# Attention, dense MLP and a two-of-eight mixture of experts on one core: the last 512 tokens of the MLP in two halves, layer 2 two tiles behind layer 1, entry re-timed

## Chip, cores and metric

The kernel runs on one core of a Trainium2 chip. The metric is the device time of one execution in microseconds. Engines are named as in the profile: PE is TensorE, DVE VectorE, ACT ScalarE, POOL GpSimd, SP SyncE.

## What is computed

Three layers in a row, all in fp32 for 1536 tokens (2 batches of 768) and width 512. The heads are 2 x 8 of dimension 64.

```python
# attention with buckets: a query sees the keys whose 6 sign bits under proj equal its own
mask   = q_bucket[..., :, None] == k_bucket[..., None, :]
scores = np.where(mask, scale * q @ k.T, -1e9); scores -= scores.max(-1, keepdims=True)
x = (np.exp(scores) / (np.exp(scores).sum(-1, keepdims=True) + 1e-9)) @ v      # -> [1536, 512]
# dense MLP, 512 -> 2048 -> 512
h = x @ w_in
g = np.where(h >= 1, h, np.where(h <= -1, 0.0, (h + 1) ** 2 / 4))
x = g @ w_out
# mixture: top 2 of 8 experts, each 512 -> 1024 -> 512
noisy = x @ w_gate + np.log1p(np.exp(x @ w_noise)) * noise
out[mask] += top2_w[mask, k, None] * (np.maximum(x[mask] @ w1[e], 0.0) @ w2[e])
```

## The kernel before

Every engine has its own program, written out by hand, and semaphores tie them together. To keep fp32 accuracy at the speed of the single-pass format, each product of two fp32 operands is three matmuls: high x high, low x high, high x low. The high part is a copy in the rounded format, the low part what the copy lost.

**Attention.** 96 steps g (16 heads of 6 key tiles). In a step PE computes `scores_T` of step g + 1, one or two rows of `scores` (`score_rows`, ten steps ahead; DVE's `row_max` reads them), and `values` of step g - 1. The function `due(g, ahead, *early)` says at which step a head's preparation stands: `raw_T` (transposes q and k), `bits` (the product with proj, in two column parts x = 0 and 1), on DVE `masks` (x = 0 queries, x = 1 keys), `q_lo`, `k_lo`, `row_shift`. `masks` of a head must be made before that head's `scores`. `evict` on ACT moves a finished head's output out of PSUM, and the first `values` of the next head waits for it. `warm(n)` issues n transposes of the identity that nobody reads.

**Dense layers.** The tokens go in three chunks of 512 (`NCH`), each of four token tiles (`CH`) of 128. For each of 16 slices f of the hidden width, m = 16 ch + f, `layer1(m)` is 12 matmuls of 512 columns into one of two PSUM banks. The slice then runs through a ring of operations: ACT `over` (relu(h - 1)), DVE `clamp_h`, ACT `quad` (square), POOL `glue(m)` (their sum, the gate), ACT `gT_hi`, DVE `gT_lo`. `layer2(m)` is 12 matmuls, four token tiles of 512 output columns each. PE issues `layer1(m)`, then `layer2(m - 1)`. For the first eight slices of the first chunk the weights of layer 2 are still on their way: SP loads raw pieces (`load_out_weights`), POOL loads the high parts and subtracts (`out_weights_lo`), and after the eighth POOL normalizes the last head (`normalize`), for which the row sums take a way over DRAM: DVE `invert`, SP `store_rr` and `spread_rr`.

**Routing.** When a chunk's layer 2 is done, `y_copy` moves it to SBUF (ACT two tiles, DVE two), `r_T` transposes, ACT `r_copy`, `r_logits`, ACT `softplus`, DVE `choose`, `one_hots`, PE `ranks`, DVE `positions`, and POOL `scatter` writes each token's row twice into a DRAM table ordered by expert. This is spread over the slices of the next chunk; for the last chunk it stands behind everything. There DVE first does `first_rest`, the low part of the first quarter of expert 0's weights, and then the choice. The loads of expert 0 are released by the last `layer1` (SP, POOL). DVE then makes the tables of blocks, PE runs 60 transposes (`WARM`), and ACT loads the first block's rows when all scatters have landed.

**Experts.** 27 blocks of 128 rows, then a gather and the weighted sum.

## Time and profile before

| | us |
|---|---|
| runs (3) | 985.12, 985.26, 989.69; median 985.26 |
| the profiled execution | 987.01 |
| its span, first to last instruction | 985.2 |
| attention | 0 to 294.45 |
| dense layers | 294.45 to 585.66 |
| routing of the last chunk | 585.66 to 615.81 |
| expert blocks | 615.81 to 941 |
| gather, weighted sum, store | 941 to 985.2 |
| PE busy | 906.4 (92%) |
| DVE, ACT, POOL busy | 363.2, 339.2, 367.7 (34 to 37%) |
| PE's share of the chain that ended last | 83% |

A profile is of one execution. A row of the table of stretches has its bounds, its length, then for each engine its busy time and number of instructions, then PEclk, the granted clock of TensorE as a share of 2.4 GHz (0.50 is 1.2 GHz), the busy share of the DMA engines, and GB/s. A row of the timeline has its start, its duration, engine, line, operation, output and inputs, count, and in brackets how long the engine had been idle and what released it. The record of a matmul is longer than its share of a stream, since matmuls are pipelined: the distance of two starts is what counts.

### The profile page before, as it was taken

What the parts mean: (1) busy time and instruction counts of PE and PEld (TensorE: products, weight loads), DVE (VectorE), ACT (ScalarE), POOL (GpSimd) and SP (SyncE); (2) the same over time, 40 slices, a digit from 0 to 9 for tenths busy, and PEclk for the clock granted to TensorE, in tenths of its full rate; (3) what the DMA queues carried; (4) which work ended last, traced back from release to release, by engine and by line L of the source; (5) the groups of instructions that cost most, each with busy time, mean ns of one, the idle gap of its engine ahead of it and who ended that gap; (6) DMA issues with size and microseconds to landing.
All of it is one profiled execution on the core that took longest, in us unless ns stands there. A gap on an engine that the chain in (4) does not pass through costs nothing.

```text
span 985.2 us, 12884 instructions
## 1 busy us (share of the span) xinstructions
PE 906.4 (92%) x4172; PEld 712.4 (72%) x4173; DVE 363.2 (37%) x618; ACT 339.2 (34%) x511; POOL 367.7 (37%) x265
## 2 busy tenths in 40 slices
PE   6989999999998899999999984999999999999960
PEld 4656666666666778887888764888888888888850
DVE  5656766676601223223322324222222222222234
ACT  3445555565443334433443330222222222222210
POOL 2113323310124642223522346730350656865554
PEclk8899999999999899999999996999999999999995
DMA  4225454422116899995100078931652959796657
GB/s 97 70 66 149 113 129 121 115 57 49 41 25 206 249 291 291 291 290 151 65 1 1 37 239 263 311 100 43 218 208 68 356 213 358 256 351 223 211 161 264
DMA packets 161710, 166.17 MB, mean 169 GB/s; under 512 B 47908, under 2 KB 117124, under 8 KB 161672
## 3 DMA queue, kind: packets, MB, share of 16 engines
q1 hardware_dynamic: 132856, 96.27, 32.8%
q0 software_dynamic: 19968, 54.53, 17.7%
q10 hardware_dynamic: 8848, 14.88, 4.4%
q8 instruction: 22, 0.36, 0.2%
q14 instruction: 16, 0.13, 0.0%
HBM read 110.45 MB, written 51.95 MB: 165 GB/s over the span
## 4 chain that ended last, share of the span: by engine, by line
PE 83%; POOL 5%; issue 4%; ACT 3%; DMA 3%; DVE 2%; POOLq 0%; SPq 0%; ACTq 0%; DVEq 0%
PE ps_scores L1408 15%; PE ps_po L1432 15%; PE ps_po L1245 13%; PE ps_scores L1233 6%; PE ps_scores L1301 4%; PE ps_scores L1303 4%; PE ps_scores L1302 4%; PE ps_ab L1286 4%; PE ps_ab L1287 4%; PE ps_ab L1288 4%; PE ps_scores L1217 3%; PE ps_scores L1417 3%; PE ps_ab L1200 2%; PE ps_po L1395 1%; ACT o_sums L783 1%
## 5 line engine op out<-in xcount | busy, mean ns | idle before, releaser
L581 POOL TENSOR_TENSOR w_lo<-w_raw,w_hi 128x2048 fp32r<-128x2048 f32 (+1 forms) x47 | 180.6, 3846 | 153.9 <-DMA w_hi<-in_moe_w_dram 48.3
L1245 PE MATMUL ps_po<-probs,v_sums 128*128 128x258 f32 (+1 forms) x384 | 143.1, 496 | 5.7 <-ACT o_sums L783 5.7
L634 POOL TENSOR_TENSOR h_gate<-h_quad,h_over 128x512 f32<-128x512 f32 x48 | 61.7, 1286 | 166.8 <-ACT h_quad L812 166.4
L945 DVE TENSOR_REDUCE row_max<-ps_scores 128x1 f32<-128x768 f32 x96 | 91.6, 957 | 77.3 <-PE ps_scores L1217 76.7
L771 ACT ACTIVATE probs<-ps_scores 128x768 f32<-128x768 f32 x96 | 77.8, 810 | 97.7 <-PE ps_scores L1233 97.7
L1245 PEld LDWEIGHTS ps_po<-probs,v_sums 128*128 128x128 f32 x384 | 66.8, 192 | 60.7 <-issue 56.8
L1154 DVE TENSOR_SCALAR h_relu<-ps_scores 128x512 f32<-128x512 f32 x27 | 18.7, 691 | 243.5 <-PE ps_scores L1408 243.5
L613 POOL TENSOR_TENSOR X_T<-o_sums,row_rinv 64x512 f32<-64x512 f32 (+1 forms) x32 | 34.0, 1082 | 159.0 <-DMA row_rinv<-rr_dram 158.8
L1301 PE MATMUL ps_scores<-w_hi,gT_hi 128*128 128x512 f32 x192 | 78.0, 406 | 10.3 <-DVE gT_lo L1001 10.3
L1432 PE MATMUL ps_po<-w_hi,h_T_hi 128*128 x216 | 87.2, 404 | 0.0
L1408 PE MATMUL ps_scores<-w_hi,x_T_hi 128*128 x216 | 84.9, 393 | 1.6 <-DVE x_T_lo L1149 1.6
L1408 PE MATMUL ps_scores<-w_lo,x_T_hi 128*128 x216 | 84.7, 392 | 0.0
L1408 PE MATMUL ps_scores<-w_hi,x_T_lo 128*128 x216 | 84.7, 392 | 0.0
L1432 PE MATMUL ps_po<-w_lo,h_T_hi 128*128 x216 | 84.5, 391 | 0.0
L1001 DVE TENSOR_TENSOR gT_lo<-h_gate,gT_hi 128x512 fp32r<-128x512 f32 x48 | 33.2, 692 | 137.0 <-ACT gT_hi L815 137.0
L1303 PE MATMUL ps_scores<-w_hi,gT_lo 128*128 128x512 f32 x192 | 76.4, 398 | 0.0
L1302 PE MATMUL ps_scores<-w_lo,gT_hi 128*128 128x512 f32 x192 | 76.4, 398 | 0.0
L1286 PE MATMUL ps_ab<-mlp_xT_hi,w_hi 128*128 128x512 f32 x192 | 75.1, 391 | 0.0
L1287 PE MATMUL ps_ab<-mlp_xT_lo,w_hi 128*128 128x512 f32 x192 | 74.9, 390 | 0.0
L1288 PE MATMUL ps_ab<-mlp_xT_hi,w_lo 128*128 128x512 f32 x192 | 74.7, 389 | 0.0
L1233 PE MATMUL ps_scores<-op_a 77*128 77x512 f32 x192 | 68.9, 440 | 5.1 <-DVE op_b L937 4.2
L997 DVE TENSOR_SCALAR h_clamped<-ps_ab 128x512 f32<-128x512 f32 x48 | 33.2, 691 | 75.0 <-ACT h_over L810 73.9
(170 smaller groups left out, 1497.2 us busy)
## 6 DMA issues: line engine op xcount, KB each, us to landing
w_raw<-in_moe_w_dram SPq DMA_DIRECT2D x32, 1024.0 KB, 7.4
w_hi<-in_moe_w_dram POOLq DMA_DIRECT2D x32, 1024.0 KB, 8.0
rows_dram<-zero_row SPq DMA_DIRECT2D x1, 26624.0 KB, 96.3
done_dram<-zero_row SPq DMA_DIRECT2D x1, 7936.0 KB, 123.4
x_rows<-rows_dram ACTq DMA_DIRECT2D x29, 256.0 KB, 4.4
done_dram<-y_rows ACTq DMA_DIRECT2D x27, 256.0 KB, 2.8
w_hi<-in_moe_w_in_dram POOLq DMA_DIRECT2D x8, 512.0 KB, 4.5
w_raw<-in_moe_w_in_dram SPq DMA_DIRECT2D x8, 512.0 KB, 3.8
```

What stands on the lines that cost most here:

```text
L581: return pool.tensor_tensor(w_lo[:, slot, bass.ds(at, n)], w_raw[:, slot, bass.ds(at, n)], w_hi[:, slot, bass.ds(at, n)].bitcast(F32), ALU ...
L945: dve.reduce_max(mx[:, h % 2, t:t + 1], s_bank(s), AX_X).then_inc(s_max_made, 1)
L1233: ins = pe.matmul(ps_st[:, at:end], op[0:rows, n % (4 if op is A else 2), QT + c, :], half_op(op, n, rows, 0)[:, at:end], start=(op is A), ...
L1245: ins = pe.matmul(ps_po[:, at:end], VS[:, n % 2, c, :], Pf[:, g % 3, at:end], start=(c == 0), stop=(c == QT - 1))
L1286: pe.matmul(h[:, :], win_h[:, kc, fs], xTh[:, ch % 2, kc, :], start=(kc == 0), stop=False)
L1287: pe.matmul(h[:, :], win_h[:, kc, fs], xTl[:, ch % 2, kc, :], start=False, stop=False)
L1288: ins = pe.matmul(h[:, :], win_l[:, kc, fs], xTh[:, ch % 2, kc, :], start=False, stop=(kc == KC - 1))
L1301: pe.matmul(y, gTh[:, m % 2, xs], wout_h[:, f, :], start=(f == 0), stop=False)
L1302: pe.matmul(y, gTh[:, m % 2, xs], wout_l[:, f, :], start=False, stop=False)
L1303: ins = pe.matmul(y, gTl[:, m % 2, xs], wout_h[:, f, :], start=False, stop=(f == NF - 1))
L1408: ins = pe.matmul(ps_s[:, c * BANK:(c + 1) * BANK], x[:, kc, :], w[:, bass.ds(at + (kc * FE + c * BANK), BANK)], start=(kc == 0 and w is h ...
L1432: ins = pe.matmul(ps_o[:, :], x[:, fc, :], w[:, bass.ds(at + (W1N + fc * DM), DM)], start=(fc == 0 and x is hTh and w is hi), stop=(fc == ...
```

## The change

- The last chunk becomes two phases of 256 tokens (`TILES` = 4, 4, 2, 2): layer 1 has 256 columns there, layer 2 two token tiles, in different PSUM banks for the two phases (`Y_BANK`). The first half's routing is spread over the second half's slices; only two tiles are routed behind everything.
- PE issues `layer2(m - 2)` behind `layer1(m)` instead of `layer2(m - 1)`, and copies, transposes and routing steps move by one slice.
- The last phase's output tiles are copied one by one, each as soon as its last matmul is done (`s_end_done`).
- At the entry of the dense layers `invert` of the last head stands at slice 0 instead of 2, and SP's loads of w_out stand partly ahead of the store and the spread of the row sums.
- In the attention, `warm(24)` ahead of the first `scores_T`; `masks` of head 3 earlier; `scores` of step 8 behind `values`; `bits(h, 0)` ahead of `values` for all heads.
- POOL issues the scatters of one phase spread over slices 11 to 15, at most two per slice.

```diff
+    FIRST_T = [CH * c for c in range(NCH)] + [NT - CH // 2]
+    TILES = [b - a for a, b in zip(FIRST_T, FIRST_T[1:] + [NT])]
+    NPH = len(TILES)
+    X_PART = [(c, 0) for c in range(NCH)] + [(NCH - 1, BANK // 2)]
+    Y_BANK = [0] * NCH + [CH // 2]
...
-        F_SOFTPLUS, F_RANK, F_XT = 6, 9, 11
+        F_SOFTPLUS, F_RANK, F_XT = 7, 10, 11
...
             sp.wait_ge(s_pv_done, STEPS)
-            load_out_weights(LATE)
+            for i in range(LATE, LATE + 3):
+                load_out_weights(i)
             store_rr(HEADS - 1)
+            for i in range(LATE + 3, HALF0 - 1):
+                load_out_weights(i)
             spread_rr(HEADS - 1)
-            for i in range(LATE + 1, HALF0):
-                load_out_weights(i)
+            load_out_weights(HALF0 - 1)
...
-            pool.wait_ge(s_h_ready, NCH * NF)
+            pool.wait_ge(s_h_ready, NPH * NF)
             expert_hi(0, 0)
             expert_hi(0, 1)
-            pool.wait_ge(s_l2_done, NCH * NF)
+            pool.wait_ge(s_end_done, TILES[-1])
...
+                if g == 7:
+                    masks(3, 0)
                 if len(rows) > 1:
                     row_max(rows[1])
+                if g == 7:
+                    masks(3, 1)
...
-                    if m == 2:
+                    if m == 0:
                         invert(HEADS - 1)
...
-                if rows:
+                if rows and g != 8:
                     scores(rows[0])
+                if (h := due(g, 17, 12, 10, 12, 14)) is not None:
+                    bits(h, 0)
                 if 0 <= g - 1 < STEPS:
                     values(g - 1)
+                if g == 8:
+                    scores(rows[0])
...
+                if g == QT - 1 - LEAD:
+                    warm(24)
...
-                if m >= 1:
-                    layer2(m - 1)
-            layer2(NCH * NF - 1)
+                if m >= 2:
+                    layer2(m - 2)
+            layer2(NPH * NF - 2)
+            layer2(NPH * NF - 1)
...
-            for x in range(CH - 1):
-                r_T(END + x)
-            r_logits(END)
-            r_T(NT - 1)
-            for x in range(1, CH):
-                r_logits(END + x)
-            ranks(NCH - 1)
+            for t in range(FIRST_T[-1], NT):
+                r_T(t)
+            for t in range(FIRST_T[-1], NT):
+                r_logits(t)
+            ranks(NPH - 1)
```

VectorE at steps 6 to 9 of the attention, before (L945 row maximum, L950 and L955 row shift, L921 masks):

```order
21 L945 TENSOR_REDUCE row_max<-ps_scores 128x1 x3
22 L950 SCALAR_TENSOR_TENSOR row_shift<-row_max 128x6
23 L955 STREAM_TRANSPOSE row_shift_T<-row_shift 32x32 x4
24 L921 TENSOR_SCALAR op_a<-ps_ab,c_q 12x768
25 L921 TENSOR_SCALAR op_a<-ps_ab,c_k 12x768
26 L945 TENSOR_REDUCE row_max<-ps_scores 128x1
```

and after (L973, L978 and L983, L949):

```order
21 L973 TENSOR_REDUCE row_max<-ps_scores 128x1 x2
22 L949 TENSOR_SCALAR op_a<-ps_ab,c_q 12x768
23 L973 TENSOR_REDUCE row_max<-ps_scores 128x1
24 L949 TENSOR_SCALAR op_a<-ps_ab,c_k 12x768
25 L978 SCALAR_TENSOR_TENSOR row_shift<-row_max 128x6
26 L983 STREAM_TRANSPOSE row_shift_T<-row_shift 32x32 x4
```

The masks moved ahead of the last row maximum and of the row shift.

TensorE at the first step of a head in the middle of the attention, before (L1217 scores, L1245 values, L1200 bits, L1233 scores_T):

```order
560 L1217 MATMUL ps_scores<-op_a 128x256
561 L1245 MATMUL ps_po<-probs,v_sums 128x512
562 L1245 MATMUL ps_po<-probs,v_sums 128x258
563 L1200 MATMUL ps_ab<-raw_T,proj_x 76x512
564 L1233 MATMUL ps_scores<-op_a 128x512
```

and after (L1255, L1283, L1238, L1271):

```order
561 L1255 MATMUL ps_scores<-op_a 128x256
562 L1238 MATMUL ps_ab<-raw_T,proj_x 76x512
563 L1283 MATMUL ps_po<-probs,v_sums 128x512
564 L1283 MATMUL ps_po<-probs,v_sums 128x258
565 L1271 MATMUL ps_scores<-op_a 128x512
```

The product for the bits moved from behind the values to before them.

TensorE behind the last layer 2 slice, before (L1320 transposes, L1332 logits, L1341 and L1345 ranks):

```order
1998 L1320 MATMUL ps_po<-ident,X_53 128x128 x4
1999 L1320 MATMUL ps_ab<-ident,X_53 128x128 x8
2000 L1332 MATMUL ps_po<-w_gate_noise,x_T_end 128x16 x4
2001 L1320 MATMUL ps_po<-ident,X_53 128x128 x4
2002 L1332 MATMUL ps_po<-w_gate_noise,x_T_end 128x16 x12
2003 L1341 MATMUL ps_po<-chosen,before 128x32
```

and after (L1368, L1381, L1391):

```order
2198 L1368 MATMUL ps_po<-ident,X_53 128x128 x4
2199 L1368 MATMUL ps_ab<-ident,X_53 128x128 x4
2200 L1381 MATMUL ps_po<-w_gate_noise,x_T_end 128x16 x8
2201 L1391 MATMUL ps_po<-chosen,before 128x16
```

Half of the transposes and of the logits moved into the second half's slices.

## Rows read from the trace of the kernel before

**Rows 1.** Table of stretches; PE's busy time comes first, PEclk behind POOL's.

```profile
20.99:33.27 12.28, 10.33 (x30) 7.19 (x31) 5.15 (x6) 2.43 (x3) 0.00 (x0) 0.54 0.08 17
52.92:59.62 6.70, 3.14 (x8) 1.79 (x7) 4.50 (x10) 0.81 (x1) 0.00 (x0) 0.75 0.25 79
294.45:358.33 63.88, 55.82 (x231) 44.99 (x230) 12.97 (x20) 21.00 (x32) 36.09 (x26) 0.95 0.80 237
358.33:578.75 220.42, 218.51 (x1021) 181.08 (x1019) 65.27 (x136) 87.61 (x138) 65.38 (x54) 1.00 0.50 146
578.75:585.66 6.91, 4.63 (x13) 3.24 (x12) 0.69 (x1) 0.62 (x1) 2.33 (x3) 0.75 1.07 372
585.66:615.81 30.15, 16.30 (x136) 15.37 (x137) 14.50 (x70) 4.45 (x10) 17.74 (x12) 0.72 0.86 288
```

**Rows 2.** Chain that ended last, 575 to 640: start, us, what.

```profile
576.08 0.70 ACT h_over L810
...
579.63 0.63 ACT gT_hi L815
...
581.03 0.50 PE ps_scores L1301
...
630.30 5.44 PE ps_scores L1408 x24
```

**Rows 3.** Timeline of PE, two waits in the attention.

```profile
20.99 0.98 PE L1233 MATMUL ps_scores<-op_a 77*128 77x512 f32 x2 [4.19 <-DVE op_b L937]
...
56.64 0.98 PE L1217 MATMUL ps_scores<-op_a 76*128 76x512 f32 x2 [3.56 <-DVE op_a L921]
```

**Rows 4.** Table of stretches, 60 transposes at the tail.

```profile
602.00:604.00 2.00, 2.00 (x10) 2.00 (x11) 1.79 (x11) 0.00 (x0) 1.39 (x3) 0.50 1.03 397
606.00:608.00 2.00, 2.00 (x21) 2.00 (x20) 0.00 (x0) 0.00 (x0) 1.67 (x3) 1.00 1.00 408
```

**Rows 5.** Timeline of DVE ahead of 56.64.

```profile
52.42 0.96 DVE L945 TENSOR_REDUCE row_max<-ps_scores 128x1 f32<-128x768 f32 x1 [0.71 <-PE ps_scores L1217]
...
55.53 1.01 DVE L921 TENSOR_SCALAR op_a<-ps_ab,c_k 12x768 fp32r<-12x768 f32 x1
```

**Rows 6.** Waits of PE, 84 to 295: us in total, times, longest.

```profile
PE ps_po L1245 <- ACT o_sums L783: 5.7, 13, 0.8
```

**Rows 7.** Timeline of SP and POOL, dense entry.

```profile
312.27 3.34 SPq L454 DMA_DIRECT2D w_raw<-in_moe_w_out_dram  x6
...
318.18 2.36 POOL L581 TENSOR_TENSOR w_lo<-w_raw,w_hi 128x1024 fp32r<-128x1024 f32 x1 [5.48 <-DMA w_raw<-in_moe_w_out_dram]
```

**Rows 8.** Groups of POOL by form: us in all, ns of one.

```profile
L613 POOL TENSOR_TENSOR X_T<-o_sums,row_rinv 64x512 f32<-64x512 f32 x16 | 21.5, 1346 | 74.7 <-DMA row_rinv<-rr_dram 74.7
L613 POOL TENSOR_TENSOR X_T<-o_sums,row_rinv 64x256 f32<-64x256 f32 x16 | 13.1, 818 | 84.3 <-DMA row_rinv<-rr_dram 84.2
```

**Rows 9.** Timeline of PE, 512 and 256 columns, then values.

```profile
273.44 0.52 PE L1233 MATMUL ps_scores<-op_b 128*128 128x512 f32 x2
273.79 1.46 PE L1245 MATMUL ps_po<-probs,v_sums 128*128 128x512 f32 x4
```

**Rows 10.** Waits of PE, 295 to 586.

```profile
PE ps_po L1341 <- DVE chosen L1037: 1.9, 2, 1.0
```

**Rows 11.** Timeline of the tail, DVE, ACT, POOL.

```profile
586.89 2.28 DVE L1076 TENSOR_TENSOR w_lo<-w_raw,w_hi 128x2048 fp32r<-128x2048 f32 x1
...
592.83 0.20 ACT L833 ACTIVATE r_exp<-ps_po 128x32 f32<-128x32 f32 x1 [2.22 <-PE ps_po L1332]
...
597.41 1.03 POOL L642 DMA_INDIRECT rows_dram<-X,pos  x1 [9.96 <-DVE pos L1052]
```

**Rows 12.** Instructions on w_hi, POOL's load at 579.55 and its landing.

```profile
L668 POOL DMA_DIRECT2D w_hi<-in_moe_w_dram x1: 767/767/767, 579.5 to 579.5; - x1
...
DMA to landing us min/median/max: 6.7/6.7/6.7
```

220 lines of the change are left out of this document (124 added, 96 removed).

## The prediction

> **What bounds the kernel now.** I first read the list of groups and the chain of waits: TensorE holds the chain for 83% of the span, so the time is TensorE's work plus the places where it stands still. Then I cut the span at those places with the table of stretches [rows 1]. It has six rows that matter here. Times are of the profiled execution (span 985.2 us, execution 987.01 us, so 1.8 us lie around the span; the three unprofiled runs have a median of 985.26 us, 1.75 us below the profiled one). Each stretch tells how much of it TensorE wasted: 20.99 to 33.27 runs at a granted clock of 0.54, nearly all at 1.2 GHz; 52.92 to 59.62 is a stall with half clock behind it; 294.45 to 358.33 is the entry of the dense layers; 358.33 to 578.75 is their dense middle; 578.75 to 585.66 is the last half-tile; 585.66 to 615.81 is the routing of the last chunk, in which nothing useful is left for TensorE. The stages of the experts and of the mixing come after 615.81 and the change does not touch them.
>
> A unit for all that follows: 24 matmuls of 512 columns at full clock stand in the chain with 5.44 us [rows 2]. So one tile of layer 1 (a slice m, 12 matmuls) is 2.72 us, one of layer 2 too, and a step of both 5.44.
>
> **1. Attention, the first wait.** TensorE stands idle for 4.19 us before the first scores_T at 20.99 [rows 3], and then runs at half clock until 33 [rows 1]. The change puts 24 transposes of the identity there. At full clock 21 such transposes start in 2.00 us [rows 4], so 24 take about 2.4 us and fit into the 4.19: they cost nothing if they end before 20.99, which waits for VectorE anyhow. What they may buy is the clock. Of the 12.28 us stretch 10.33 are busy; at 2.4 GHz these would be some 5.6, at most 4.75 saved, but the row maxima of VectorE between two score tiles do not shrink. Followed tile by tile I get 8.8 us for the stretch: **3.5 saved**, bounds 0 (the 1.8 us of idle time that stay suffice to lose the clock) and 4.75. I take 3.5, because the same rows show that transposes alone raise the clock: 0.50 at 602 to 604, 1.00 at 606 to 608, with nothing but transposes on TensorE [rows 4].
>
> The Trainium skill, "TensorE: Matmul & The Clock Gate", section "Part 4: PE-mode transpose", says that transposes in that mode do not count as TensorE activity for the clock. By that rule this term would be 0 instead of 3.5; the rows named before it contradict the rule.
>
> **2. Attention, masks of the fourth head.** scores(18) waits for its masks until 56.64, idle 3.56 us; VectorE makes them behind two row maxima and a row shift (row maximum 52.42, masks to 56.54) [rows 3, 5]. Afterwards masks(3, 0) stand between the two row maxima and masks(3, 1) right behind the second: with 1.01 each and a row maximum of 0.96 VectorE ends the second mask at about 54.8. And the values of step 8 now run in that wait, where TensorE has reached 52.92. So the tile that starts at 59.62 starts at about 55.25: 4.4 saved. The row shift, moved past the masks, delays the next row maximum by 0.7 and TensorE with it. **3.7 saved**, bounds 2 (the masks only) and 4.4.
>
> **3. Attention, every head.** At a head's first value product TensorE waits 0.41 for the eviction of the head before, 13 times, 5.7 in all [rows 6]. bits(h, 0), 512 columns in full fp32, so far behind these values, now stands before them, and it lasts longer than the wait. It exists for the heads up to 15, so the last three of the 13 waits, the longest among them (0.8), have no bits left to fill them. I give these three 1.6 and the other ten the rest: **4.1 saved**, bounds 3 and 5.
>
> **4. Dense layers, entry.** Up to 358.33 TensorE did ten tiles of layer 1 and nine of layer 2: 19 x 2.72 = 51.7 of 63.88 [rows 1], so 12.2 are lost. Three causes, all in the trace: layer 2 of tile 0 waits for its gate; at tile 3 GpSimd waits 5.48 us for a raw piece of w_out, which SyncE issues only at 312.27 because it stands behind the store of the row sums, released by VectorE's invert at tile 2 [rows 7]; then half clock; then the normalize step of GpSimd before tile 8. Afterwards invert comes at tile 0, three pieces are issued ahead of the store, and layer 2 runs two tiles behind, which gives each gate 5.44 us more. GpSimd's own loop in this phase is a glue of 1.3 (its like takes 1.346 [rows 8]), 1.4 until the low gate is ready (579.63 to 581.03 [rows 2]) and the subtraction of a piece, 2.36 [rows 7]: 5.1 per tile, below 5.44, so it does not fall behind TensorE; the slack of two tiles also covers the 2.3 of normalize. **11.9 saved** (0.3 stays for the start), bounds 7 (one stall stays) and 12.2. What is late next is nothing until the first routing.
>
> **5. Dense layers, last chunk in halves.** Layer 2 keeps its columns. Layer 1 becomes 384 matmuls of 256 columns for 192 of 512. The trace has pairs of 512 and 256 columns: such a pair starts at 273.44 and the next work at 273.79 [rows 9], 0.35 for both, so 0.1235 for the 256. 384 x 0.1235 = 47.4 against 16 x 2.72 = 43.5: **+3.9**, bounds 0 (half of 0.2267 each) and 8 (twice the excess of 0.0102 over that half, since one pair of starts tells it no better).
>
> The Trainium skill, same page, section "Back-to-back issue gap", has 262 cycles for 256 columns, which is 0.109 us; by that the term would be -1.6 and not +3.9. The pair in the trace shows 0.1235.
>
> The routing of the first half moves onto TensorE's path. Middle: 220.42 us [rows 1] hold 76 tiles, 206.7, and two routings, 13.7; one is 6.85, of which 0.95 is the wait for VectorE's choice (1.9 in two) [rows 10]. Two tiles of four and their ranks: **+3.3**. In steps of 2.8 us instead of 5.44 VectorE has less time for the choice. I put the wait at 2.6 in the first half and 2.1 in the second, against 0.95 before, and about 1 more for the smaller copies: **+4.8**, bounds 2 and 8. GpSimd has two scatters beside a glue in four of these steps, about 3.3 against 2.8, which the lag of two tiles hides, and which costs up to 2 if it does not (within the bounds).
>
> **6. The last tile.** 6.91 [rows 1] become 2.72 plus a wait of about 0.5: the chain from layer 1's end to layer 2 is 4.95 at 512 columns [rows 2]; at 256 it is about 3.0, and two more half tiles, 2.72, cover it instead of 2.72 before a chain of 4.95. **3.7 saved**, bounds 2 and 4. Sum of 4 to 6: 11.9 + 3.7 - 3.9 - 3.3 - 4.8 = 3.6.
>
> **7. The tail.** Call the end of the last layer 2 tile T (585.66 before). Before: routing scalars at T + 7.2, first scatter T + 11.75, seven more every 1.3 us [rows 11], first expert matmul T + 30.15 [rows 1]. Afterwards there are two tiles: softplus can start at T + 3.3. But first_rest stands on VectorE before the choice, and it needs the first w_hi quarter, which took 6.7 us to land from 579.55 [rows 12]. Its release is the end of the last layer 1, which was T - 9.6 and is T - 4.6 now, and GpSimd's glue precedes it: issue T - 2.3, landing T + 4.4 to 5, first_rest of 2.28 us [rows 11] ends at T + 7.3. So **a new wait takes the place of the removed one**. Choice to positions is 3.3 for two tiles: positions at T + 10.6, four scatters of 1.29 instead of eight, the last at T + 14.7. Tables take 4.8 as before, to T + 15.4, and 60 warm-up transposes 8.6 (5.7 at the one and 11.4 at the other rate of [rows 4], half of each), to T + 24. The rows, behind w_hi in the same queue, are scattered by about T + 19 and loaded by T + 23.5. Both end together, then 2.2 to the first expert matmul: T + 26. That is 4 less than 30.15, and since TensorE comes straight from its transposes, the first block's layer (7.4 us at mixed clock) should be near 5.44: **6 saved**, bounds 2 and 9.
>
> **Sum.** 3.5 + 3.7 + 4.1 + 3.6 + 6.0 = 20.9. On the span: 985.2 - 20.9 = 964.3, on the profiled execution 987.01 - 20.9 = 966.1; on the median, which the forecast is for: 985.26 - 20.9 = 964.4 us.
>
> **The rivals.**
> (a) The clock stays low after the first wait, whether by the 1.8 us of idle time that remain or because transposes do not hold it there: term 1 is lost, 985.26 - 17.4 = 967.9. For it: everything ahead of 20.99 is short work with gaps. Against it: transposes alone raise the clock in the tail [rows 4]. This is also what the rule of the Trainium skill quoted under term 1 would give.
> (b) The tail is bound by transfers: 8.4 MB of weights now start 5 us later relative to T. If the rows wait for them until T + 24, the tail gains nothing: about 970.
> (c) The entry stays bound by the pieces of w_out (the move does not do what it says): with a stall of the old size left, 8 us more, 972; with (a) as well, 975.
> (d) Slower: the ring of a half tile, ScalarE over, VectorE clamp, ScalarE quad, GpSimd glue, ScalarE gate. At 512 columns it goes from 576.08 to 579.63 plus 0.52, 4.07 us [rows 2]; there it hides behind 5.44. If halving the width saves nothing, 32 half tiles last 4.07 instead of 2.84: +39, 1004 us. It decides as soon as the ring exceeds 2.84, and the kernel is slower than before from 2.84 + 20.9 / 32 = 3.5 us on. Against it: GpSimd's same operation takes 818 ns for 256 columns and 1346 for 512 [rows 8], a factor of 0.61, which makes the ring 2.5.
>
> **Chances.** Forecast 0.55; (a) 0.2; (b) 0.1; (c) 0.09; (d) 0.03; the rest, 0.03, for a sum better than forecast. The likeliest case's own range is 960 to 968; (a), (b) and part of (c) carry the upper end, the bounds of terms 5 and 7 the lower: 957 to 974. A measurement of this kernel tells about 0.5%, 5 us, from no change, so faster means below 980.3: 0.94; within: 0.03; slower: 0.03.
>
> **What the profile afterwards would show.** Term 1: a granted clock near 1 in the 12 us behind the first scores_T, which still starts at 21. Term 2: no idle time above 1 us near 53. Term 3: the wait of the values for the eviction falls from 13 to about 3. Term 4: no wait of layer 2 for the low gate before the last tile. Term 5: half steps of 2.84, waits of the ranks of 2 to 3 us. Term 7: VectorE's choice starts right behind first_rest at T + 7, not at T + 3.5; first expert matmul at T + 26. I am wrong if half steps take above 3 us, or if the first expert matmul comes after T + 29.

## The result and the profile after

The changed kernel takes 977.23 us (median of 4 runs, 976.34 to 978.15) against 986.67 before (median of 4 runs, 985.12 to 989.69). The ratio is 0.9901, with a 95% interval of 0.9872 to 0.9930. The kernel became faster by about 1%, half of what was forecast, and the time lies above the forecast range of 957 to 974. The profiled span fell from 985.2 to 974.6 us, by 10.6 where the sum had 20.9.

From the page of the kernel after: the span, the busy time of PE and DVE, and the shares of the chain that ended last.

```profile
span 974.6 us, 13550 instructions
PE 906.1 (93%) x4398; PEld 724.2 (74%) x4399; DVE 382.0 (39%) x662; ACT 349.2 (36%) x561; POOL 369.4 (38%) x281
PE 83%; DVE 6%; POOL 4%; issue 3%; DMA 2%; ACT 1%; POOLq 0%; SPq 0%; ACTq 0%; DVEq 0%
```

PE's share of the chain is the same 83% as before, but DVE's went from 2% to 6%, while POOL's, ACT's and DMA's fell by one or two points each. DVE is also busy for 382.0 us instead of 363.2, though the change gives it hardly more to compute. Those are the first two signs of what went wrong.

The table of stretches of the kernel after answers to [rows 1]. The first stretch is the one behind the first scores_T, the second the eighth step of the attention, the third the dense layers up to the first routing, then the first half of the last chunk with its entry, the second half, and the tail:

```profile
20.86:33.04 12.18, 10.23 (x31) 7.28 (x31) 5.47 (x6) 2.43 (x3) 0.00 (x0) 0.58 0.08 17
52.51:57.27 4.76, 4.25 (x19) 2.59 (x17) 4.39 (x7) 2.53 (x4) 0.00 (x0) 1.00 0.15 31
286.46:379.20 92.74, 92.74 (x410) 76.70 (x409) 25.82 (x40) 38.24 (x59) 45.20 (x34) 1.00 0.95 273
462.13:520.02 57.89, 55.35 (x358) 50.11 (x357) 16.88 (x57) 24.41 (x55) 18.37 (x23) 0.97 0.08 28
520.02:575.30 55.28, 51.84 (x335) 45.96 (x333) 17.21 (x54) 25.08 (x57) 19.42 (x25) 1.00 0.14 46
575.30:606.43 31.13, 13.78 (x113) 12.95 (x113) 26.47 (x63) 2.37 (x6) 20.15 (x11) 0.67 0.92 320
```

The third row is the entry as it was meant: PE is busy for all of its 92.74 us, and 34 tiles of 2.72 are 92.5. The first row has hardly changed (12.28 at 0.54 before, 12.18 at 0.58 now). The last row is the surprise: the tail, which routes two tiles instead of four, is 31.13 us long, not 26, and in it VectorE is busy for 26.47 us instead of 14.50.

For the comparison the span is cut at starts of matmuls that both traces have. The tail is counted here from the start of the last matmul of layer 2 (585.17 before, 574.93 after) to the first expert matmul (615.81, 606.43).

| stretch | before | after | saved | forecast |
|---|---|---|---|---|
| up to the 4th tile of scores_T (op_b part) | 33.71 | 33.47 | 0.2 | 3.5 |
| 4th to 7th tile | 8.30 | 10.33 | -2.0 | 0 |
| 7th to 11th tile (masks) | 18.20 | 13.82 | 4.4 | 3.7 |
| 11th tile to the first layer 1 (bits) | 234.27 | 228.84 | 5.4 | 4.1 |
| dense layers | 290.69 | 288.47 | 2.2 | 3.6 |
| tail | 30.64 | 31.50 | -0.9 | 4 |
| blocks, gather, store | 369.4 | 368.2 | 1.2 | 2 |
| sum | 985.2 | 974.6 | 10.6 | 20.9 |

The 6.0 of term 7 stand in two rows: some 4 for the tail, some 2 for the first block's layer, which was to run at full clock. That layer took 7.28 us before and 7.08 after (615.81 to 623.09, 606.43 to 613.51); the other 1.0 of the row stands in no step that was looked at. So two terms brought next to nothing, the clock (0.2 of 3.5) and the tail, and a loss of 2.0 came that was in no term.

The chain of waits of the kernel after, 565 to 612, shows the tail (start, us, what):

```profile
572.65 6.10 DMA w_hi<-in_moe_w_dram
578.84 2.29 DVE w_lo L1114
...
588.91 5.11 DVE tab_hend L1153
...
595.37 4.01 DVE r_rank L1164
...
600.41 4.50 DVE mix L1176
...
605.60 0.70 DVE x_T_lo L1187
606.43 5.64 PE ps_scores L1455 x17
```

Three short steps of VectorE last 5.11, 4.01 and 4.50 us. They work on 8 to 24 elements per partition. GpSimd's timeline in the kernel after says what stands beside them:

```profile
588.49 0.97 POOL L654 DMA_INDIRECT rows_dram<-X,pos  x1 [0.30 <-issue]
589.48 4.50 POOL L594 TENSOR_TENSOR w_lo<-w_raw,w_hi 128x2048 fp32r<-128x2048 f32 x1
594.67 4.65 POOL L594 TENSOR_TENSOR w_lo<-w_raw,w_hi 128x2048 fp32r<-128x2048 f32 x1 [0.69 <-DMA w_raw<-in_moe_w_dram]
600.35 4.53 POOL L594 TENSOR_TENSOR w_lo<-w_raw,w_hi 128x2048 fp32r<-128x2048 f32 x1 [1.02 <-DMA w_raw<-in_moe_w_dram]
```

The subtractions end at 593.98, 599.32 and 604.88; VectorE's three steps end at 594.02, 599.38 and 604.91. Each time VectorE stands still until GpSimd is through. Before, GpSimd was busy with eight scatters until 607.46, and by then VectorE had finished this bookkeeping (its last step ends at 605.27). DVE and POOL before:

```profile
601.70 0.16 DVE L1115 TENSOR_SCALAR tab_hend<-r_sums 128x8 int32<-128x8 f32 x1
...
607.48 13.52 POOL L581 TENSOR_TENSOR w_lo<-w_raw,w_hi 128x2048 fp32r<-128x2048 f32 x3
```

With four scatters the subtractions moved forward, into the bookkeeping.

The same happens once in the attention of the kernel after (timeline of all engines):

```profile
39.96 2.35 POOL L594 TENSOR_TENSOR w_lo<-w_raw,w_hi 128x1024 fp32r<-128x1024 f32 x1 [33.07 <-DMA w_raw<-in_moe_w_in_dram]
...
41.03 2.09 DVE L965 TENSOR_TENSOR op_b<-raw_T,op_b 64x768 fp32r<-64x768 f32 x1
...
43.38 0.59 PE L1271 MATMUL ps_scores<-op_a 77*128 77x512 f32 x2 [2.05 <-DVE op_b L965]
```

k_lo (L965), 0.95 us before, takes 2.09, and PE waits 2.05 for it. Before, the same two met as well, but in the other order, and GpSimd was the one that lasted longer, 2.91 instead of 2.35:

```profile
40.38 0.95 DVE L937 TENSOR_TENSOR op_b<-raw_T,op_b 64x768 fp32r<-64x768 f32 x1
...
40.67 2.91 POOL L581 TENSOR_TENSOR w_lo<-w_raw,w_hi 128x1024 fp32r<-128x1024 f32 x1 [33.75 <-DMA w_raw<-in_moe_w_in_dram]
```

The trace of the kernel before had shown the other direction too. Three times in its attention a row_shift of 0.17 us lasts 1.85 to 2.30 beside a subtraction and ends with it, for example:

```profile
107.67 1.91 DVE L950 SCALAR_TENSOR_TENSOR row_shift<-row_max 128x6 fp32r<-128x6 f32 x1
...
107.21 2.35 POOL L581 TENSOR_TENSOR w_lo<-w_raw,w_hi 128x1024 fp32r<-128x1024 f32 x1 [4.03 <-DMA w_hi<-in_moe_w_in_dram]
```

PE hardly waited for it there, and the prediction did not look at it.

In the dense part PE waits for four things in the kernel after; these are the two longest (us in total, times, longest), the others are 0.5 and 0.4 us for copies:

```profile
PE ps_po L1391 <- DVE chosen L1073: 5.5, 3, 2.5
PE ps_scores L1346 <- DVE gT_lo L1035: 0.5, 1, 0.5
```

and the wait of the values for the eviction, which answers to [rows 6]:

```profile
PE ps_po L1283 <- ACT o_sums L798: 1.6, 3, 0.8
```

### The profile page after: what moved, and what is told of

Read it like the earlier page. It is cut to its first block, busy times and chain, and to the rows that moved or that the text cites. A ratio compares the mean times of both kernels' runs of the same rounds, so it can differ in the third digit from the quotient of the medians.

```text
span 974.6 us, 13550 instructions
## 1 busy us (share of the span) xinstructions
PE 906.1 (93%) x4398; PEld 724.2 (74%) x4399; DVE 382.0 (39%) x662; ACT 349.2 (36%) x561; POOL 369.4 (38%) x281
## 4 chain that ended last, share of the span: by engine, by line
PE 83%; DVE 6%; POOL 4%; issue 3%; DMA 2%; ACT 1%; POOLq 0%; SPq 0%; ACTq 0%; DVEq 0%
PE ps_scores L1455 15%; PE ps_po L1479 15%; PE ps_po L1283 12%; PE ps_scores L1271 7%; PE ps_ab L1332 4%; PE ps_ab L1333 4%; PE ps_ab L1331 4%; PE ps_scores L1346 4%; PE ps_scores L1348 4%; PE ps_scores L1347 4%; PE ps_scores L1255 4%; PE ps_scores L1464 3%; PE ps_ab L1238 2%; POOL h_gate L647 1%; PE ps_ab L1229 1%
## 5 line engine op out<-in xcount | busy, mean ns | idle before, releaser
L1283 PE MATMUL ps_po<-probs,v_sums 128*128 128x258 f32 (+1 forms) x384 | 141.2, 491 | 1.6 <-ACT o_sums L798 1.6
L647 POOL TENSOR_TENSOR h_gate<-h_quad,h_over 128x512 f32<-128x512 f32 (+1 forms) x64 | 64.7, 1010 | 165.2 <-ACT h_quad L828 164.7
L973 DVE TENSOR_REDUCE row_max<-ps_scores 128x1 f32<-128x768 f32 x96 | 91.5, 955 | 69.1 <-PE ps_scores L1255 68.7
L1283 PEld LDWEIGHTS ps_po<-probs,v_sums 128*128 128x128 f32 x384 | 67.4, 191 | 60.2 <-issue 55.0
L1035 DVE TENSOR_TENSOR gT_lo<-h_gate,gT_hi 128x512 fp32r<-128x512 f32 (+1 forms) x64 | 35.8, 559 | 159.0 <-ACT gT_hi L834 158.9
L1331 PE MATMUL ps_ab<-mlp_xT_hi,w_hi 128*128 128x512 f32 (+1 forms) x256 | 86.6, 338 | 0.0
L1332 PE MATMUL ps_ab<-mlp_xT_lo,w_hi 128*128 128x512 f32 (+1 forms) x256 | 86.5, 338 | 0.0
L1333 PE MATMUL ps_ab<-mlp_xT_hi,w_lo 128*128 128x512 f32 (+1 forms) x256 | 86.4, 338 | 0.0
L1271 PE MATMUL ps_scores<-op_a 77*128 77x512 f32 x192 | 65.9, 425 | 4.5 <-DVE op_b L965 3.6
L834 ACT CAST gT_hi<-h_gate 128x512 fp32r<-128x512 f32 (+1 forms) x64 | 32.9, 514 | 86.5 <-POOL h_gate L647 67.8
```

What stands on the lines that cost most here:

```text
L973: dve.reduce_max(mx[:, h % 2, t:t + 1], s_bank(s), AX_X).then_inc(s_max_made, 1)
L1271: ins = pe.matmul(ps_st[:, at:end], op[0:rows, n % (4 if op is A else 2), QT + c, :], half_op(op, n, rows, 0)[:, at:end], start=(op is A), ...
L1283: ins = pe.matmul(ps_po[:, at:end], VS[:, n % 2, c, :], Pf[:, g % 3, at:end], start=(c == 0), stop=(c == QT - 1))
L1331: pe.matmul(h, win_h[:, kc, fs], xTh[:, part % 2, kc, xs], start=(kc == 0), stop=False)
L1332: pe.matmul(h, win_h[:, kc, fs], xTl[:, part % 2, kc, xs], start=False, stop=False)
L1333: ins = pe.matmul(h, win_l[:, kc, fs], xTh[:, part % 2, kc, xs], start=False, stop=(kc == KC - 1))
```

## The experiments

Fifteen kernels were run. The start of the attention differs from run to run (the first scores_T came at 20.7 to 24.2 us), so the comparison goes by stretches of the profiles. Tiles are those of scores_T; "blocks" runs from the first relu of an expert block to the end of PE's work. Each ratio is to the kernel before as measured beside that run: its median went from 986.67 to 991.34 us over the series, so ratios can be compared and times of different rows can't. Where a kernel was executed once, its time stands in place of a ratio.

| kernel | tiles 1-4 | 4-7 | 7-11 | 11-last | dense | tail | blocks | ratio to before |
|---|---|---|---|---|---|---|---|---|
| before | 11.94 | 8.30 | 18.20 | 230.2 | 290.7 | 30.6 | 332.0 | 1 |
| changed | 12.19 | 10.33 | 13.82 | 224.8 | 288.5 | 31.5 | 331.8 | 0.9901 |
| e1 | 10.69 | 10.85 | 15.23 | 224.8 | 288.5 | 31.6 | 332.1 | 0.9874 |
| e2 | 10.62 | 10.97 | 15.25 | 224.6 | 288.5 | 27.1 | 332.0 | 0.9840 |
| e3 | 11.09 | 10.37 | 15.24 | 225.7 | 288.4 | 31.6 | 332.2 | 979.23 us |
| e4 | 8.61 | 10.73 | 13.80 | 225.3 | 288.4 | 30.1 | 331.8 | 969.65 us |
| e5 | 10.69 | 8.30 | 13.64 | 231.0 | 289.9 | 31.8 | 331.3 | 981.43 us |
| e6 | 10.80 | 10.58 | 15.56 | 226.4 | 288.5 | 31.5 | 331.8 | 977.77 us |
| e7 | 10.63 | 10.46 | 15.23 | 224.6 | 274.8 | 32.5 | 331.3 | 0.9753 |
| e8 | 12.04 | 9.19 | 13.81 | 224.9 | 288.5 | 31.6 | 331.7 | 974.41 us |
| e9 | 11.82 | 10.54 | 13.81 | 224.6 | 290.9 | 31.8 | 332.2 | 978.24 us |
| b_half | 8.57 | 9.20 | 13.81 | 225.3 | 289.8 | 31.8 | 343.0 | 0.9936 |
| b_half_w_hi_first | 8.57 | 9.20 | 13.80 | 224.8 | 287.0 | 29.2 | 341.1 | 976.71 us |
| b_full | 8.59 | 9.20 | 13.81 | 224.6 | 274.8 | 37.3 | 342.6 | 0.9856 |
| c_full | 8.58 | 8.30 | 13.65 | 224.9 | 274.8 | 33.9 | 332.1 | 0.9686 |
| c_full_w_hi_first | 8.58 | 8.30 | 13.65 | 224.8 | 274.8 | 32.8 | 331.7 | 0.9666 |
| c_half | 8.57 | 8.31 | 13.64 | 225.6 | 288.4 | 28.4 | 332.4 | 0.9773 |

**e1: GpSimd's subtractions wait for the tables.**

```diff
             pool.wait_ge(s_first_lo, 1)
+            pool.wait_ge(s_routed, 1)
             expert_rest(0, 1).then_inc(s_w1_ready, 1)
```

> The changed kernel, but GpSimd starts its first subtraction of expert weights (quarter 1 of expert 0) only when VectorE's block tables are done. In the changed kernel two VectorE steps of the routing tail last as long as a GpSimd subtraction beside them: tab_hend 5.19 us (588.83 to 594.02) beside a subtraction that ends at 593.98, where the same step took 0.16 before. Theory A, the two engines exclude each other: tab_hend is 0.16 again, the tables end near 588.9 instead of 594.1, the 60 transposes run from there for about 9.3 us, and the first expert matmul comes at about 601 instead of 606.4; 5 us less in all, ratio to the kernel before about 0.985. Theory B, VectorE waits there for something of its own (a transfer, a semaphore): the tables still end near 594, the subtraction starts after them, and the time is the same or up to 5 us longer.

Ratio 0.9874 (0.9839 to 0.9909), within noise of the changed kernel's 0.9901. VectorE's timeline of e1, from tab_hend on:

```profile
590.14 0.16 DVE L1154 TENSOR_SCALAR tab_hend<-r_sums 128x8 int32<-128x8 f32 x1
...
590.87 4.68 DVE L1163 TENSOR_TENSOR r_match<-r_match,r_done_row 128x192 f32<-128x192 f32 x1
...
596.66 4.49 DVE L1172 TENSOR_TENSOR r_first_low<-r_done_rows 128x12 f32<-128x12 f32 x1
...
601.74 4.51 DVE L1180 TENSOR_TENSOR r_mix_pick<-mix,r_first_low 128x12 f32<-128x12 f32 x1
```

tab_hend is 0.16 again, and the tables end 4.8 us earlier against the last layer 2: theory A on the exclusion holds. Its forecast for the time does not: the standstill went to other steps, and the x_T_lo on which the first expert matmul waits (606.74) stands behind all of them in VectorE's program. The step that is hit is the one that stands there when a subtraction begins; three are hit either way, as GpSimd has three subtractions.

One thing e1 leaves open. In the seven kernels with the changed tail tab_hend begins 0.65 us before the subtraction (588.83 against 589.48), beside the last scatter. In e1 it stands at the same place beside that scatter and is not held. So it is the subtraction behind the scatter that holds it, but why the trace shows the subtraction as the later one isn't shown; spans on POOL are rough.

**e2: the low part of the first weight quarter behind the tables.**

```diff
-            dve.wait_ge(raw_in[0][0], 16)
-            dve.wait_ge(hi_in[0][0], 16)
-            first_rest(0, QUARTER).then_inc(s_first_lo, 1)
             choose(NPH - 1)
...
             dve.tensor_scalar(tab_end[:], ends, 1.0, None, ALU.add).then_inc(s_routed, 1)
+            dve.wait_ge(raw_in[0][0], 16)
+            dve.wait_ge(hi_in[0][0], 16)
+            first_rest(0, QUARTER).then_inc(s_first_lo, 1)
```

> The changed kernel, but VectorE's subtraction of the first weight quarter (2.28 us, with its wait for the transfer) stands behind the block tables instead of ahead of the choice; GpSimd's first subtraction waits for it as before, so it can no longer run beside the tables. Theory A (exclusion of the two engines, and the subtraction in front of the choice as a wait of about 2 us): the choice starts at about 579.2 instead of 581.0, the tables end at about 587 instead of 594.1, the first expert matmul comes at about 599 instead of 606.4: 7 us less in all. Theory B (the exclusion is none, only the order counts): tables end at about 592, 2 us less in all. Rival C (the tail is bound by the transfers of the weights): first expert matmul not before 604.

Ratio 0.9840 (0.9805 to 0.9876). The choice starts 1.9 us and the tables end 6.9 us earlier, as expected; the tail is 4.4 shorter, not 7. The edit takes away two things at once, the subtraction ahead of the choice and the one beside the tables, and the 4.4 are for both. On ACT and PE of e2 one sees what bounds it then:

```profile
599.37 0.38 ACTq L895 DMA_DIRECT2D x_rows<-rows_dram  x1
...
605.73 0.79 PE L1455 MATMUL ps_scores<-w_hi,x_T_hi 128*128 x1 [3.20 <-DVE x_T_lo L1187]
```

The load of the first rows goes out at 599.37 because it waits for the scatters, the last of which was issued at 590.30: 9 us for its landing, against 3.8 before (606.49 to 610.27). Behind that VectorE's mix is hit again (4.25 us from 599.95) and PE waits 3.20 for x_T_lo. The transposes of the rows could not start before 601.88, when the rows had landed, so without that wait the first expert matmul would come a good 1 us earlier and no more. So the transfers (rival b) and the exclusion both stand there, one behind the other.

**e3 and e4: the 24 transposes, and transposes in the gaps behind them.**

```diff
-                if g == QT - 1 - LEAD:
-                    warm(24)
```

> The changed kernel without the 24 transposes ahead of the first scores_T. Theory A (they only put off the fall of the clock from 18.9 to 22.8, and VectorE's and ScalarE's steps between the score tiles hide the rest): the first value product comes 0.8 us later (29.7 instead of 28.9) and the fourth scores_T 0.2 us later (33.7 instead of 33.5); the whole kernel changes by under 0.5 us. Theory B (they are worth what was forecast, 3.5 us): the fourth scores_T comes near 37.

```diff
             for g in range(FIRST_STEP, STEPS + 1):
+                if g == 0:
+                    warm(7)
                 if 0 <= g + 1 < STEPS:
                     scores_T(g + 1)
...
                 if len(rows) > 1:
+                    if g == 0:
+                        warm(9)
                     scores(rows[1])
```

> The changed kernel with 7 more transposes in the gap behind the first scores_T (0.90 us) and 9 more in the gap ahead of the second row of scores (1.05 us), so that TensorE is never idle for long between 21 and 27. Theory A (it is the idle gaps behind the first scores_T that let the clock fall at 22.8, and transposes keep it up): granted clock 1.00 from 20 to 33, the fourth scores_T at about 31 instead of 33.5, 2.5 us less. Theory B (transposes don't count for the clock, or VectorE's row maxima bound the stretch): clock 0.50 from 23 on as now, the fourth scores_T at 33.5 to 35, time the same or up to 1.5 us longer.

Without the transposes tiles 1 to 4 take 11.09 us; with them 10.6 to 12.2 in the eight runs that have them and no more. They are worth nothing that these runs tell. With 16 more in the two gaps the stretch falls to 8.6, and so it does in the six later kernels that have them (8.57 to 8.59), against 10.6 to 12.2 in the ten kernels that don't. Stretches of e4 from 21 on (columns as in [rows 1]), all at a granted clock of 1.00:

```profile
21.00:23.00 2.00, 1.86 (x13) 1.49 (x13) 1.69 (x2) 0.81 (x1) 0.00 (x0) 1.00 0.40 92
23.00:25.00 2.00, 1.94 (x16) 1.61 (x14) 0.96 (x1) 0.81 (x1) 0.00 (x0) 1.00 0.03 8
25.00:27.00 2.00, 1.65 (x7) 1.21 (x8) 0.96 (x1) 0.65 (x1) 0.00 (x0) 1.00 0.00 0
```

In the changed kernel the clock is 1.00 at 20 to 22 and 0.50 from 23 to 32. So the 24 transposes did keep it up, over the 1.56 us of idle time ahead of the first scores_T, and it fell behind the next gap of 0.90 us (0.80 from 22 to 23), before the gap of 1.05. e4 fills both gaps, so it doesn't tell whether the first alone would have done. The term of 3.5 was right for a clock that stays up: 12.2 of the changed kernel's profile minus 8.6 is 3.6, e1's 10.7 minus 8.6 is 2.1.

**e5: the bits back behind the values.**

```diff
                 if rows and g != 8:
                     scores(rows[0])
-                if (h := due(g, 17, 12, 10, 12, 14)) is not None:
-                    bits(h, 0)
                 if 0 <= g - 1 < STEPS:
                     values(g - 1)
...
+                if (h := due(g, 17, 12, 10, 12, 14)) is not None:
+                    bits(h, 0)
                 if (h := due(g, 16, 12, 10, 12, 14)) is not None:
                     bits(h, 1)
```

> The changed kernel with bits(h, 0) back behind the values. Measured between score tiles, since the start of the attention differs between runs by up to 3 us: from the 11th to the last scores_T the kernel before takes 230.2 us, the changed one 224.8. Theory A (the early bits fill the wait for the eviction, 0.66 us for each of ten heads less by this stretch's own steps): 230.2 to 231 again, 13 waits for the eviction. Theory B (something else in the change shortened this stretch): it stays near 225.

The stretch is 231.0 again and the waits for the eviction are 13 times, 5.8 us: the early bits are worth 5.4 to 6.2 there. But tiles 4 to 7 fall from 10.3 to 8.30. Between the tiles 4 and 5 the early bits delay a row maximum by 0.9 us (it starts 3.46 us behind the 4th tile in the changed kernel, 2.57 in e5), and PE with it. And they push k_lo behind GpSimd's subtraction: in e5 k_lo starts first again, by 0.08 us (39.38 against 39.46), takes 0.95, and the subtraction 3.11. e8 takes the two apart.

**e6: the masks back.**

```diff
-                if g == 7:
-                    masks(3, 0)
                 if len(rows) > 1:
                     row_max(rows[1])
-                if g == 7:
-                    masks(3, 1)
...
-                if (h := due(g, 15, 7, 9, 11, 13)) is not None and h != 3:
+                if (h := due(g, 15, 7, 9, 11, 13)) is not None:
                     masks(h, 0)
-                if (h := due(g, 14, 7, 8, 11, 13)) is not None and h != 3:
+                if (h := due(g, 14, 7, 8, 11, 13)) is not None:
                     masks(h, 1)
```

> The changed kernel with the masks of the fourth head back behind the row maxima and the row shift. Theory A: the stall of about 3.5 us ahead of the scores of the fourth head returns, in whole or less what the values of step 8 now fill (1.1): from the 4th to the 11th scores_T 26.5 to 28 us, against 24.2 to 26.2 in the runs of the changed order. Theory B (the stall was the clock or a transfer): it stays at 24 to 26.

The timelines of PE and DVE of e6:

```profile
58.12 0.59 PE L1251 MATMUL ps_scores<-op_a 76*128 76x512 f32 x2 [2.26 <-issue]
...
57.01 1.01 DVE L949 TENSOR_SCALAR op_a<-ps_ab,c_k 12x768 fp32r<-12x768 f32 x1
```

The wait is back with 2.26 us (3.56 less the values that now run in it), where the changed kernel has 0.51, and it ends when the second mask is made (58.02). Tiles 7 to last take 242.0 against 238.6 in the changed kernel and 240.0 in e1: the masks are worth 2.0 to 3.4, and the rest of the 4.4 is left for the values in the gap, by difference. The 4th to 11th tile took 26.1, below the expected 26.5 to 28 and inside what the kernels with the changed order show (24.2 to 26.2), so that row alone decides nothing; the wait does.

**e7: no halves.** `FIRST_T` loses its last entry, `Y_BANK` is zero for all phases, and the tail's transposes go through three banks as before.

```diff
-    FIRST_T = [CH * c for c in range(NCH)] + [NT - CH // 2]
+    FIRST_T = [CH * c for c in range(NCH)]
...
-    Y_BANK = [0] * NCH + [CH // 2]
+    Y_BANK = [0] * NCH
```

> The changed kernel with the last chunk whole again (three phases of four tiles), layer 2 still two tiles behind, and everything in the attention and at the dense entry as changed. Theory A (the halves cost 9.3 us in the dense part, as the two traces have it when the 11.8 of the entry are taken out, and the shorter tail is eaten by VectorE's standstill beside GpSimd's subtractions): dense part 279 to 280 us against 288.7, tail 30 to 31, so 8 to 10 us less than the changed kernel, ratio to the kernel before about 0.98. Theory B (the halves pay for themselves in the tail): time as the changed kernel or longer.

Ratio 0.9753 (0.9712 to 0.9794) against the changed kernel's 0.9901. The dense part is even shorter than expected, 274.79 us:

```profile
289.54:564.33 274.79, 272.88 (x1262) 226.62 (x1260) 78.97 (x158) 109.29 (x172) 103.65 (x82) 1.00 0.61 179
```

96 tiles of 2.72 and two routings of 6.85 are 274.8, so nothing is lost beyond what two routings cost: the wait for the last gate is gone too. It was the second tile of distance that removed it, not the halves to which term 6 gave it. The halves cost 13.7 us in the dense part and shorten the tail by 1.0: 12.7 us less without them.

**e8: the first subtraction behind k_lo.**

```diff
                     pool.wait_ge(win_in[i], 16)
+                    if i == 0:
+                        pool.wait_ge(s_lo_made, 4)
                     rest(0, i * PIECE, PIECE).then_inc(s_win_split, 1)
```

> The changed kernel, but GpSimd's first subtraction of w_in (2.35 us, near 40) waits until VectorE has made k_lo of the second head. In the changed kernel k_lo takes 2.09 to 2.75 us beside that subtraction in every run, and TensorE waits 2.05 to 2.70 for it; before it took 0.95, and GpSimd's subtraction 2.91 instead of 2.35. Theory A (the two engines exclude each other, whoever comes first): k_lo 0.95, TensorE's wait ahead of the 7th scores_T 0.5 to 1.0, 1.2 to 1.7 us less from the 4th to the 11th scores_T than the 25.6 to 26.2 of e1 to e3. Theory B (k_lo waits for ScalarE's copy or the transfer): no change there.

The timeline of e8:

```profile
40.78 0.95 DVE L967 TENSOR_TENSOR op_b<-raw_T,op_b 64x768 fp32r<-64x768 f32 x1
41.76 1.01 DVE L951 TENSOR_SCALAR op_a<-ps_ab,c_k 12x768 fp32r<-12x768 f32 x1
41.92 2.37 POOL L594 TENSOR_TENSOR w_lo<-w_raw,w_hi 128x1024 fp32r<-128x1024 f32 x1 [35.01 <-DVE op_b L967]
```

k_lo is 0.95 again. The masks behind it, which read PSUM, keep their 1.01 beside the whole subtraction: not every step of VectorE is held. Tiles 4 to 7 fall to 9.19, 1.1 below the changed kernel and 1.2 to 1.8 below e1, e2, e3 and e7, and 7 to 11 take 13.8. In those four runs the stall was 2.1 to 2.7 us and tiles 7 to 11 took 15.2; in e1 the granted clock behind the stall was 0.72 from 46 to 50. In the changed kernel's profile the stall was 2.05 and the clock stayed at 1.00, so the other 1.4 us come and go with the clock.

**e9: the dense entry as before, layer 2 still two behind.**

```diff
-            for i in range(LATE, LATE + 3):
-                load_out_weights(i)
+            load_out_weights(LATE)
             store_rr(HEADS - 1)
-            for i in range(LATE + 3, HALF0 - 1):
-                load_out_weights(i)
             spread_rr(HEADS - 1)
-            load_out_weights(HALF0 - 1)
+            for i in range(LATE + 1, HALF0):
+                load_out_weights(i)
...
-                    if m == 0:
+                    if m == 2:
                         invert(HEADS - 1)
```

> The changed kernel with SyncE's order of the w_out pieces and VectorE's invert at the dense entry as they were before; layer 2 stays two slices behind. The dense part is 288.7 us in the changed kernel. Theory A (the stalls of the entry came from both, so two slices of slack alone don't remove the wait for the raw piece): 3 to 8 us of the 11.8 come back, dense part 292 to 296. Theory B (the two slices of slack alone removed them): 288.7 to 289.5.

Dense 290.9, that is 2.5 us more than in the changed kernel. But the 2.5 don't all stand at the entry. The stretches of e9, from the first layer 1 slice to the 17th and from the 33rd to the last matmul of layer 2:

```profile
286.03:369.00 82.97, 82.39 (x362) 67.55 (x361) 22.75 (x36) 34.04 (x53) 42.65 (x32) 1.00 0.90 264
462.78:576.95 114.17, 108.21 (x690) 97.14 (x689) 34.06 (x110) 49.16 (x111) 37.81 (x47) 0.97 0.10 35
```

In the changed kernel the same two take 81.86 and 112.80. The order of the transfers and the place of invert are worth 1.1 us, of which 0.58 is one wait of layer 2 at 338.96, and the other 1.4 are the granted clock, which here falls behind two waits of the ranks instead of one. The distance of two tiles alone is worth 10.8 of the 11.9. Theory B was nearly right: without the 1.4 the dense part would be 289.5.

**The kernels that put it together.** b_half, b_half_w_hi_first and b_full have the gaps filled (e4), the first subtraction late (e8) and the bits of head 1 behind the values. In the tail VectorE makes the low parts of two quarters right behind the tables, and the rest of its bookkeeping stands behind the first block:

```diff
-            expert_rest(0, 1).then_inc(s_w1_ready, 1)
+            pool.wait_ge(s_w1_ready, 1)
             expert_rest(0, 2)
...
             dve.tensor_scalar(tab_end[:], ends, 1.0, None, ALU.add).then_inc(s_routed, 1)
+            for x in range(2):
+                dve.wait_ge(raw_in[0][x], 16)
+                dve.wait_ge(hi_in[0][x], 16)
+                first_rest(x * QUARTER, QUARTER).then_inc((s_first_lo, s_w1_ready)[x], 1)
```

> The changed kernel, halves kept, with everything the runs so far point to. Tail: VectorE makes the choice and the tables first, then the low parts of both first weight quarters (2.28 us each) in GpSimd's place, the rest of its bookkeeping (20 short steps) stands behind the first block; the 60 transposes start before the tables; GpSimd issues the third and fourth weight quarter behind the scatters. Attention: transposes in the gaps, first subtraction behind k_lo, bits of the second head late. Theory A (exclusion of VectorE and GpSimd, then transfers, bound the tail): first expert matmul 19.5 to 21 us behind the last layer 2 instead of 31.3; attention 5 us shorter; span 955 to 958 against 974.6. Theory B (the rows' way through DRAM bounds the tail whatever the order): first expert matmul not before 25, span 961 or more.

> As b_half, but GpSimd issues the third and fourth weight quarter ahead of the scatters, as the changed kernel does. Theory A (the scatters' packets stand behind 2 MB of weights in GpSimd's queue, whose transfers end 18 to 20 us behind the last layer 2): first expert matmul at 24 to 26 instead of about 20. Theory B (the order in that queue doesn't matter): as b_half.

> As b_half, but the last chunk whole again (as in e7), with the 60 transposes behind the tables. Theory A (the halves cost 13.7 us in the dense part and give back at most 10 in the tail once it is mended): dense part 275.0 instead of 288.7, first expert matmul 28 to 30 us behind the last layer 2, 3 to 5 us less in all than b_half, span 951 to 954. Theory B (once the tail is mended the halves pay): longer than b_half.

All three missed what was expected: b_half 0.9936 (0.9906 to 0.9965), b_full 0.9856 (0.9798 to 0.9915), b_half_w_hi_first a span of 974.9 us in its one run. The timeline of b_half (DVE, POOL and PE):

```profile
584.65 4.48 DVE L1116 TENSOR_TENSOR w_lo<-w_raw,w_hi 128x2048 fp32r<-128x2048 f32 x2
...
584.97 5.01 POOL L656 DMA_INDIRECT rows_dram<-X,pos  x1 [0.30 <-issue]
...
615.09 4.45 DVE L1186 TENSOR_SCALAR r_done_row<-r_sums 128x8 f32<-128x8 f32 x1
619.58 5.51 DVE L1187 TENSOR_TENSOR r_match<-iota_e,expert_of 128x192 f32<-128x192 f32 x1
...
634.04 1.12 PE L1472 MATMUL ps_scores<-ident,h_relu 128*128 128x128 f32 x4 [8.81 <-DVE h_relu L1167]
```

Here GpSimd is the one that is held: a scatter that takes 0.97 lasts 5.01, since it begins 0.3 us behind VectorE's two subtractions, 4.48 together, and ends 0.85 behind them. The same in b_full. In e2 and b_half_w_hi_first, where the last scatter began 0.5 us ahead of VectorE's first subtraction, neither is held (0.97 and 2.28). And the bookkeeping behind the first block stalls again, now in front of VectorE's part of the blocks, so the blocks take 11 us more. The order of the queue went against me: with the weights first (b_half_w_hi_first) the tail is 29.2, with the scatters first 31.8, though there the held scatter has its part.

The last three have the gaps filled, the first subtraction late, and the bits of the heads 1 to 3 behind the values. c_full and c_full_w_hi_first have no halves and VectorE's tail as in the change. c_half has the halves, and in its tail VectorE does the choice, the tables and all bookkeeping before the two quarters, and the 60 transposes run ahead of the tables' end. In c_full and c_half GpSimd loads the third and fourth quarter behind the scatters:

```diff
-            expert_hi(0, 2)
-            expert_hi(0, 3)
             for t in range(FIRST_T[-1], NT):
                 for c in range(2):
                     scatter(t, c)
+            expert_hi(0, 2)
+            expert_hi(0, 3)
```

> No halves (as e7), the attention with transposes in the gaps, the first subtraction behind k_lo, and the bits of the heads 1 to 3 behind the values; in the tail VectorE's order is as changed, and only GpSimd's loads of the third and fourth weight quarter stand behind the scatters. Theory A (the rows of the first block are bound by the queue that they share with 2 MB of weights: in e7 they are issued 6.9 us behind the last scatter): the rows' load is issued 3 to 4 us behind the last scatter, the first expert matmul comes 29 to 30.5 us behind the last layer 2 instead of 32.3; 4th to 7th scores_T 8.3 us instead of 9.2; 1 to 2 us less in all than c_full_w_hi_first. Theory B (the later weights only move the wait to the second layer of the first block or into the blocks behind it): tail shorter, but the blocks longer by the same or more, time as c_full_w_hi_first or longer.

> As c_full, but the third and fourth weight quarter ahead of the scatters, as in every kernel before: e7 with the three edits of the attention. Dense part 275.0, tail 32.3, blocks 331.3 as in e7, attention up to the dense part 260 behind the first scores_T instead of 265: e7 less 4 to 6 us, ratio to the kernel before about 0.970.

> The changed kernel with its halves, the attention as c_full, and a tail in which no two-operand step of VectorE stands beside a subtraction or a scatter of GpSimd: choice, tables, the other bookkeeping, then the low parts of the first two weight quarters, all on VectorE; the third and fourth quarter are loaded behind the scatters and subtracted by GpSimd from then on. Theory A (exclusion was what ate the shorter tail, here and in b_half, where a scatter stood still for 4 us beside VectorE's 4.5 us and the bookkeeping for 11 us behind the first block): first expert matmul 21 to 24 us behind the last layer 2, blocks 331 to 332 as in the changed kernel, 8 to 12 us less in all than the changed kernel, but still slower than c_full_w_hi_first or level with it, since the halves cost 13.7 in the dense part. Theory B (the transfers bound it): first expert matmul at 26 or later.

Ratios: c_full 0.9686 (0.9657 to 0.9715), c_full_w_hi_first 0.9666 (0.9646 to 0.9687, median 958.23 us; c_full beside it has 958.62, which is no difference), c_half 0.9773 (0.9757 to 0.9789). ACT's load of the rows and PE's transposes of them in c_full:

```profile
579.90 0.37 ACTq L897 DMA_DIRECT2D x_rows<-rows_dram  x1
586.57 1.12 PE L1454 MATMUL ps_po<-ident,x_rows 128*128 128x128 f32 x4 [7.33 <-DMA x_rows<-rows_dram]
```

and in c_full_w_hi_first:

```profile
582.88 0.37 ACTq L897 DMA_DIRECT2D x_rows<-rows_dram  x1
585.51 1.11 PE L1454 MATMUL ps_po<-ident,x_rows 128*128 128x128 f32 x4 [6.21 <-DMA x_rows<-rows_dram]
```

With the scatters first, they land 4.5 us behind their last issue instead of 8.1 (575.45 to 579.90, 574.78 to 582.88), as expected; but the load of the rows then takes 6.7 us instead of 2.6, beside 2 MB of weights. The wait only moved: the tail is 33.9 us against 32.8, the blocks are level, and theory A on the queue falls. In c_half no step of VectorE is held any more, and the tail is still 28.4: the load goes out at 591.10 and the transposes start at 598.72. Theory B holds there, the transfers bound the tail once the exclusion is gone: PE waits 10.5 us for the rows. And c_half is slower than c_full_w_hi_first, by 11 us of median: in these runs the halves do not pay even with the tail mended.

## Why the prediction was wrong, step by step

- **Term 7, the tail, 6.0: this step failed, and by the most.** T is 575.30 after. Its first part went as written, and a little faster: a new wait for w_hi ahead of the choice (the landing took 6.10), first_rest to T + 5.8 (forecast 7.3), positions at T + 9.0 (10.6), the last scatter issued at T + 13.2 (14.7). The step "Tables take 4.8 as before" was false: they took 9.8, to T + 18.8 (15.4). Behind them the transposes took 9.1 (8.6), VectorE's mix was held once more, and the first expert matmul came at T + 31.1 instead of T + 26, past the T + 29 that the prediction named as the sign of being wrong. I had asked what is late next on PE and in the transfers, and not what GpSimd would do with the time of the four scatters that fell away. It began its subtractions inside VectorE's bookkeeping, and the two exclude each other. e1 shows the exclusion itself, e2 that 4.4 us can be had back (its tail is T + 26.7), c_half that without any held step the transfers hold it at T + 28.0. That is rival (b) as the second bound, not the first. The 2 us for the first block's layer did not come either, 0.2 did.
- **Term 1, the clock, 3.5: failed, as rival (a) had it.** 0.2 was left. Neither of the two reasons given under (a) is the one: the 24 transposes did hold the clock, for 2 us beyond the first scores_T. It then fell behind a gap of 0.90 us, which the forecast had seen only as idle time that does not shrink. e4 gives 2.1 to 3.6 for a clock that stays up.
- **The loss of 2.0 between the tiles 4 and 7 was in no term.** e8 gives 1.1 of it to k_lo beside a subtraction, and c_full_w_hi_first the other 0.9 to the early bits of the heads 2 and 3 (8.30 with both undone; with the bits of head 1 alone late, in b_half, it stays at 9.20). e5 shows that the early bits caused both parts. Term 3 called the bits free because they fill a wait; where no wait stands they cost.
- **Term 2, the masks: right in mechanism, 4.4 for 3.7**, at the upper bound of 4.4. e6 shows that masks and values share it. In e1, e2, e3 and e7 the same stretch takes 15.2, so that 3.0 are saved; there the clock falls behind the longer wait for k_lo.
- **Term 3, the bits: right in mechanism, 5.4 for 4.1.** The waits fell from 5.7 to 1.6, exactly the 4.1. The other 1.3 stand in no wait; e5 shows that they belong to the bits as well.
- **Term 4, the entry: right**, 11.9 forecast; 11.9 by the row (12.2 lost before, 92.74 - 92.5 = 0.2 now). e9 divides it: 10.8 from the distance, 1.1 from the order of the transfers and the place of invert. Rival (c), a stall of the old size, stayed away even with the old order.
- **Terms 5 and 6, the halves: right in size, wrong in who pays.** A half step came at 2.82 for 2.84; the waits of the ranks were 2.54 and 2.04 for 2.6 and 2.1. What I left out is that PE's clock falls behind the 2.54 (0.70 from 502.95 to 508.70). The dense part came at 287.0, 288.5 or 289.9 in the runs with halves, in steps of 1.4: b_half_w_hi_first keeps the clock behind both waits, the changed kernel loses it behind one, e5 behind both. Those 1.4 are what the dense part is short of its 3.6. Against the same kernel without halves they cost 13.7, not the 3.9 + 3.3 + 4.8 - 3.7 = 8.3 of the sum, since the 3.7 of the last tile belongs to the distance of two.
- **Rival (d)**, the ring of a half tile, did not come: half steps of 2.82 us leave no wait of layer 2 but the last, 0.5. (Its ring at 512 columns is 4.18 by the row, not 4.07, since the last copy takes 0.63; that changes nothing here.)

That e7 came at 965.31 us, next to the forecast's 964.4, says nothing for it: e7 is another kernel, and the kernel before took 990.37 beside it. The range was too narrow: each term had its own bound, and a coupling between two engines that wait for no semaphore of each other had none.

## What to carry to other kernels

When a change takes work off an engine that bounds nothing, ask what that engine does next and beside what it will then run: here GpSimd's subtractions came 8 us nearer to the last layer 2 (22.3 us behind it before, 14.6 after) and stopped VectorE three times. Look in the trace for pairs of steps on VectorE and GpSimd that end at the same moment, and for a step that is longer than its like; the list of waits does not show them, only the durations do. The trace before the change had such pairs already, row_shift in the attention. And price a split of work against the kernel that has everything else of the change: the gain that I gave to the halves came from the distance of two tiles, and without the halves the kernel runs some 13 us faster.

## What the runs showed of the hardware

**VectorE and GpSimd exclude each other, in both directions.** VectorE's k_lo, 0.95 alone, takes 2.09 to 2.75 beside a subtraction that is under way; steps of 0.16 to 0.36 take 4.0 to 5.5; GpSimd's subtraction takes 2.91 behind k_lo instead of 2.35, and its scatter, 0.97 alone, 5.01 behind two subtractions of VectorE. Not every pair is held: masks that read PSUM keep their 1.01, the tensor_reduce r_base keeps 0.35 beside a subtraction (594.99 in the changed kernel), and a scatter that is under way neither holds VectorE's subtraction nor is held by it. The Trainium skill, "SBUF — State Buffer", section "Who interferes with whom", says that the two engines share one pair of ports as an exclusive lock, that an instruction of VectorE with two SBUF inputs contends with a GpSimd instruction that reads SBUF, and that whichever is issued first holds it to its end. For k_lo, r_match, r_rank and mix, with two inputs in SBUF, the traces agree, with the numbers above. tab_hend, r_done_row and r_den have one input, and what they wait for was not tried beyond e1.

**Transposes kept the clock up.** Sixteen transposes in two gaps held the granted clock at 1.00 over a stretch that runs at 0.50 without them, in seven kernels out of seven. The Trainium skill, "TensorE: Matmul & The Clock Gate", section "Part 4: PE-mode transpose", says that the upper level of the clock does not engage for transposes in that mode. e4 decides against it for these transposes, which the trace records as MATMULs; whether they run in that mode it doesn't show.

**Moving a transfer in a queue moved the wait, not the end.** With about 2 MB of weights still to come, the rows of the first block were in SBUF 10.7 to 11.1 us behind the last scatter's issue in both orders (574.78 to 585.51, 575.45 to 586.57).
